# Attention on one core: two normalisations of ScalarE change places with the exponential in three steps of a head pair

## The edit

In the steps in which VectorE takes low parts (i is 1, 3 or 5, in a pair that prepares a next one) the normalisation of the unit that ended two tiles ago is issued on ScalarE ahead of the exponential of tile i+1, and no longer behind it. In step 7, and in the last pair, the order stays.

```diff
                 for i in range(NT):
                     if has_prev if i < 1 else has_tiles:
                         take_transposes(*back(hp, i, par, 1))
+                    ended = (has_prev if i < 2 else has_tiles) and role((i - 2) % NT)[3]
+                    low_step = has_prep and i - 1 in SLOT.values()
+                    if ended and low_step:
+                        normalise(*back(hp, i, par, 2))
                     if has_tiles and i < NT - 1:
                         exp_tile(hp, i + 1, par)
                     elif has_prep and i == NT - 1:
                         exp_tile(hp + 1, 0, 1 - par)
-                    if (has_prev if i < 2 else has_tiles) and role((i - 2) % NT)[3]:
+                    if ended and not low_step:
                         normalise(*back(hp, i, par, 2))
```

## The program it belongs to

```python
# q, k, v: (4 batches, 8 heads, 576, 64), float32; tau = 0.02
scores = scale * np.matmul(q, k.transpose(0, 1, 3, 2))
thresh = np.max(scores, axis=-1, keepdims=True) - tau
scores = np.where(scores >= thresh, scores, -1000000000.0)
scores = scores - np.max(scores, axis=-1, keepdims=True)
attn = np.exp(scores)
attn = attn / (np.sum(attn, axis=-1, keepdims=True) + 1e-09)
return np.matmul(attn, v).astype(np.float32)
# behind it: rows to experts by argmax, a two-layer MLP per expert, LayerNorm and a channel MLP
```

## Baseline

| what | value |
|---|---|
| time, median of 3 runs | 1150.46 us (1149.76 to 1152.14) |
| the profiled execution | 1149.84 us, span 1148.1 us |
| PE busy in 80 to 120 us | 38.93 of 40.00 us |
| DVE, ACT busy in 80 to 120 us | 32.51, 29.65 us |
| exponential, L1000 ACT x144 | 107.0 us busy, mean 743 ns, 69.0 us idle before them, 67.3 of it for DVE negm L1199 |
| mask, L1208 DVE x128 | 104.6 us busy, mean 817 ns, 69.9 us idle before them, 69.0 of it for ACT e_sb L1000 |
| maximum, L1199 DVE x144 | 108.1 us busy, mean 751 ns, 1.5 us idle before them |
| PV product, L724 PE x1152 | 149.9 us busy, 14.4 us idle before them, 12.5 of it for ACT x_pair L1024 |

### Profiler output for the unedited kernel

The page is one execution under the profiler, slowest core; times in us unless marked ns, Lnnn a source line. Parts: engine busy times, 40 slices in busy tenths (PEclk is TensorE's granted clock), DMA queues, the critical chain, the costliest instruction groups (busy, mean ns, idle before and its releaser), DMA issues.

```text
span 1148.1 us, 20283 instructions
## 1 busy us (share of the span) xinstructions
PE 1094.5 (95%) x6658; PEld 987.0 (86%) x6659; DVE 519.1 (45%) x1188; ACT 407.2 (35%) x821; POOL 362.8 (32%) x413
## 2 busy tenths in 40 slices
PE   6999999999999769999999999999999999999996
PEld 5899999999999648888888888898989989898995
DVE  6878888788787652232232233440312213031110
ACT  5767776777777601111111112420201102021110
POOL 1233333211111066698689992201101010010000
PEclk9999999999999869999999999999999999999999
DMA  8222332223225058745536634100101010010000
GB/s 232 65 54 61 74 74 53 53 73 75 63 53 179 22 165 314 226 158 198 183 115 221 231 99 148 45 3 21 35 19 38 10 46 0 18 37 9 19 1 28
DMA packets 104065, 100.88 MB, mean 88 GB/s; under 512 B 65056, under 2 KB 74272, under 8 KB 103520
## 3 DMA queue, kind: packets, MB, share of 16 engines
q1 hardware_dynamic: 91040, 71.54, 20.5%
q0 software_dynamic: 4880, 16.00, 4.5%
q10 hardware_dynamic: 8112, 12.89, 3.6%
HBM read 73.95 MB, written 22.03 MB: 84 GB/s over the span
## 4 chain that ended last, share of the span: by engine, by line
PE 66%; issue 22%; POOL 6%; DVE 2%; POOLq 1%; ACT 0%; DVEq 0%
PE scores L963 6%; PE scores L965 6%; PE scores L964 6%; PE scores L877 4%; PE scores L879 4%; PE ptr L877 4%; PE scores L878 4%; PE ptr L879 4%; PE ptr L878 4%; PE bankx L877 3%; PE pvo L877 3%; PE bankx L879 3%; PE pvo L879 3%; PE pvo L878 3%; PE bankx L878 3%
## 5 line engine op out<-in xcount | busy, mean ns | idle before, releaser
L724 PE MATMUL pvo<-v_raw,pT 128*128 128x64 f32 (+1 forms) x1152 | 149.9, 273 | 14.4 <-ACT x_pair L1024 12.5
L724 PEld LDWEIGHTS pvo<-v_raw,pT 128*128 128x128 f32 x1152 | 139.8, 191 | 25.9 <-issue 24.6
L1171 ACT ACTIVATE hTc<-scores 128x384 fp32r<-128x384 f32 x96 | 46.8, 492 | 253.3 <-PE scores L965 248.2
L1208 DVE SCALAR_TENSOR_TENSOR p_two<-scores,thr,e_sb 128x576 f32<-128x576 f32 x128 | 104.6, 817 | 69.9 <-ACT e_sb L1000 69.0
L1000 ACT ACTIVATE e_sb<-scores,negm 128x576 f32<-128x576 f32 x144 | 107.0, 743 | 69.0 <-DVE negm L1199 67.3
L664 POOL DMA_INDIRECT out<-xm x18 | 17.7, 984 | 356.4 <-DVE xm L1503 356.4
L963 PE MATMUL scores<-xnT,w_hl 128*128 128x384 f32 x384 | 129.2, 336 | 0.0
L964 PE MATMUL scores<-xnT,w_hl 128*128 128x384 f32 x384 | 129.1, 336 | 0.0
L965 PE MATMUL scores<-xnT,w_hl 128*128 128x384 f32 x384 | 129.1, 336 | 0.0
L594 POOL TENSOR_TENSOR w_hl<-w_raw,w_hl 128x4096 fp32r<-128x4096 f32 x14 | 126.7, 9052 | 1.1
L514 POOL TENSOR_TENSOR thr<-neg_tau,negm 128x1 f32<-128x1 f32 x144 | 27.6, 192 | 295.9 <-DVE negm L1199 295.9
(11 more groups left out here) (228 smaller groups left out, 2220.3 us busy)
## 6 DMA issues: line engine op xcount, KB each, us to landing
w_raw<-in_moe_w SPq DMA_DIRECT2D x16, 2048.0 KB, 9.2
w_raw<-in_moe_w_ch SPq DMA_DIRECT2D x4, 2048.0 KB, 9.0
y_sorted<-y_sb ACTq DMA_DIRECT2D x25, 256.5 KB, 3.5
x_sorted<-ring SPq DMA_DIRECT2D x23, 256.0 KB, 5.7
xg<-x_sorted ACTq DMA_DIRECT2D x23, 256.0 KB, 6.1
q1T<-q1T SPq DMA_DIRECT2D x30, 144.0 KB, 2.4
q_raw<-in_q SPq DMA_DIRECT2D x32, 128.0 KB, 2.4
v_raw<-in_v SPq DMA_DIRECT2D x32, 128.0 KB, 2.4
```

The source lines that it names most:

```text
L724: mm = pe.matmul(out, pT[:, (par + i) % 2, c, :], v_raw[:, par, c, heads, :].rearrange("p h d -> p (h d)"), start=(c == 0 and i == unit[0] ...
L1208: dve.scalar_tensor_tensor(p_of(i).rearrange("p (a c) -> p a c", **two), scores[:, (par + i) % 2, :, 0:HALF], thr[:, m:m + 1], e_sb[:, (pa ...
```

## A guess before measuring

The prediction took the VectorE-ScalarE mask and exponential chain in attention as the bound: no gain there, up to 3.8 us of late exponentials, partly regained, a 2 to 3 us loss. It forecast 1153.0 us, between 1149.6 and 1156.2.

## On the chip

The kernel now needs 0.77% more time.

The changed kernel takes 1159.64 us, the median of four runs (1154.12 to 1162.22), against 1150.41 us before: a ratio of 1.0077, interval 1.0054 to 1.0099. It is slower by more than the predicted range allows. The profiled execution was the fastest of the four, 1154.12 us, span 1152.3 us.

The account below looks back on a forecast made before the run.

Parts of the forecast that it names:

- late exponential: In odd pairs' low-part steps, normalising first makes the exponential end after its mask could start: up to 0.54 us per pair, 3.8 us.
- The wait that goes lies beside the chain: TensorE's wait for the normalisation, 10.6 us in 300, mostly goes but is outside the VectorE-ScalarE chain: gain on the chain nothing.
- TensorE's lead: In odd pairs TensorE, no longer held 0.2 us in step 2, ends the next product earlier, leaving a 2 to 3 us loss.
- The even pairs: VectorE also has its sums in that step, so the exponential's result is there at 213.23, before the mask at 213.67.
- Up to 3 us faster if the lead carries over: Rival: TensorE's lead carries from pair to pair, a quarter of 12.5 us returns, 1147.5 us; chance of over 0.2% faster 0.14.

## Looking back

### Why the prediction was wrong

**The main cause, which the prediction did not have, is TensorE's clock.** Moved ahead of the exponential, step 5's normalisation frees the bank of the PV products (probabilities times V) earlier, so TensorE no longer waits for it in step 6. It has no use for the time: it runs ahead to step 7 and stands still there for 0.54 us in every pair, until step 6's normalisation, which kept its place behind the exponential. One PV product later come ten small matmuls of the logits, and behind them, in some of the pairs, the granted clock fell from 2.4 to 1.2 GHz for a while. One such fall cost 1.41 us (25.15 us from one pair's mixed tile to the next pair's, against 23.74), and the profiled execution, the fastest of four, had two. With step 5 alone reordered the kernel took 1158.79 us, 0.78% more than before: as large a loss as the whole change's, some 2.2 us of it late exponentials and the rest clock. With steps 1 and 3 alone reordered it took 1151.23 us and the clock stayed at 1.00 through attention; with the whole change and the wait in step 7 filled by repeated transposes it took 1152.79 us and the clock stayed at 1.00. The clock agrees over all executions, profiled or not: its mean was 0.984 to 0.987 in the ten with steps 1 and 3 alone and 0.984 to 0.986 in the ten with the wait filled, but 0.973 to 0.983 in the six with step 5 alone and 0.976 to 0.983 in the four of the whole change.

The three slower executions of the change have no trace. Their mean clock of 0.976 to 0.978, against 0.983 with two falls and 0.986 with none, points to more falls: at 1.41 us each, the median's loss of 9.2 us less 1.5 us of late exponentials would be five to six, an estimate.

**"The wait that goes lies beside the chain": half right.** The prediction said that VectorE and ScalarE set the pace, that TensorE's wait for the normalisation is slack, and that TensorE comes back into step with VectorE in step 7. All of that held: the wait's 10.6 us in 300 brought no time back. The step that failed is what followed from it, that the wait is therefore worth nothing wherever it goes; the sum had no term at all for the clock. TensorE's idle time did not vanish; 6.5 us of it were gathered in step 7. The prediction named the place where TensorE meets VectorE again and did not ask what stands there: the small matmuls, with a gap now just ahead of them.

**The late exponential: right in kind, too large in size.** An exponential is late when it ends after VectorE could have begun the mask that needs it. In steps 1, 3 and 5 of seven odd pairs this was to cost 0.0, 0.31 and 0.23 us, up to 3.8 us, and 2 to 3 us after what TensorE's lead gives back. Measured were 0.06, 0.17 and 0.00 us, some 1.5 us in all, and with steps 1 and 3 alone reordered, where just this is left, the kernel lost 1.2 us. In step 5 the mis-sized term is the lead: with 0.2 us less waiting in step 2 of the odd pair, the product of step 5 ended 1.45 us ahead of its mask and no longer 1.02. With step 5 alone reordered that lead is missing, and 0.31 us for that step are there. In step 3 the lead helped little, since ScalarE was at a copy until after the product had ended; there the sum was too long mainly because the exponential began 0.11 us before the normalisation's end in the trace, where the sum lays one behind the other. The even pairs lost nothing, as forecast.

**"Up to 3 us faster if the lead carries over": no.** The lead ends in step 7 of each pair, in front of the normalisation of the mixed tile, at 0.54 us in the even pairs as in the odd ones. (A quarter of 12.5 us is 3.1 us, which gives 1147.3 us and not the 1147.5 us that this way was to bring.)

**The range** of 1149.6 to 1156.2 us covered errors in the chain only. It held the profiled execution; the three with a lower clock lie outside it.

### What to carry to other kernels

When a change takes a wait from an engine that is not the bottleneck, ask where the engine will wait instead; here a gap of half a microsecond just ahead of a stretch of small matmuls cost more, by the clock, than the wait that went. So compare the granted clock by stretches before any chain of waits; that span times clock came out the same before and after was the hint here. It is a hint and no proof: in two later runs of the kernel before, the product was 1129 to 1130 us and not 1132. A test that is cheap: fill the suspected gap with repeated work and see whether the kernel gets faster.

### What the runs showed of the hardware

That the place of a gap counts, and not its length or the sum of the gaps alone: TensorE waited less after the change (6.5 us in 300 and not 10.6), and its clock fell. With a wait of 0.70 us in step 6 of every pair the clock stayed at 1.00 through attention in the profiled execution (1151.23 us over ten runs). With one of 0.54 us in step 7, one PV product ahead of the logits, it fell twice and three times in two profiled executions. With one of 0.19 to 0.28 us there it still fell twice; with none at all it did not fall. Which of the pairs fell changed from kernel to kernel: the clock fell behind step 7 of the sixth and the twelfth pair after the change, and of the fifth and the eleventh with the wait filled in part. After the change all pairs have the same gap, so the gap is not the only condition. What the others are the runs don't tell. Nor is the kernel before quite free of a lower clock: two of its 17 later runs, not traced, had 0.982 and 0.981, at 1152.20 and 1153.07 us against a median of 1150.05 us.

The Trainium skill, page "TensorE: Matmul & The Clock Gate", section "A second HAM failure mode: psum-queue depth-cycling", tells of a kernel in which TensorE idles often and briefly between groups of matmuls and swings between two clock levels. The traces agree in kind, with 0.54 us for the idle time and 1.41 us for a fall.
